# Attention with three query and key buffers and one copy for both heads, in a fused attention, dense and routed-experts kernel

## What was changed

Queries and keys get three buffers (`QKS`); their loads are made for the pair three ahead, and the values' for the next pair; a pair's store is issued after the loads of the pair behind it. The 4 batches are all written out, without a loop. The transposed probabilities of a group's two heads go to one PSUM tensor of two banks (`ps_t`), `transposes` makes both units behind `attend`, and ScalarE copies both with one instruction in the odd slot. In the experts the slots of phase 1 have a table of their own, and the comparison of rows with slot numbers is made in two halves, each with its semaphore count.

```diff
+QKS = 3
@@ SyncE
-            def batch(b, last):
-                for pr in range(PAIRS):
-                    i = pr % 2
-                    more = not (last and pr >= PAIRS - 2)
-                    if more:
-                        sp.wait_ge(s_scores, UNITS * b + 4 * (pr + 1))
-                        load_q(PAIRS * b + pr + 2, i)
-                        load_k(sp, PAIRS * b + pr + 2, i)
-                        sp.wait_ge(s_pv, UNITS * b + 4 * (pr + 1) + SEED)
-                        load_v(PAIRS * b + pr + 2, i)
-                    sp.wait_ge(s_x0, GROUPS * b + 2 * (pr + 1) + SEED)
-                    sp.dma_start(x0_d[pr, :, bass.ds(b, 1), :].rearrange("p b s -> p (b s)"), x02[i])\
-                        .then_inc(s_x0out[i], 16)
+            for pair in range(B * PAIRS):
+                if pair + QKS < B * PAIRS:
+                    sp.wait_ge(s_scores, 4 * (pair + 1))
+                    load_q(pair + QKS)
+                    load_k(sp, pair + QKS)
+                if pair:
+                    if pair + 1 < B * PAIRS:
+                        sp.wait_ge(s_pv, 4 * pair + SEED)
+                        load_v(pair + 1)
+                    store(pair - 1)
+            store(B * PAIRS - 1)
@@ all engines of the attention
-            for j in range(UNITS):
-                slot(0, j, lambda lag, j=j: j >= lag)
-            with engine.Fori(1, B) as b:
+            for b in range(B):
                 for j in range(UNITS):
-                    slot(b, j, lambda lag: True)
+                    slot(b, j, lambda lag, b=b, j=j: b > 0 or j >= lag)
@@ TensorE
             def transposes(b, x):
-                j = x % UNITS
-                w, kw = kind(j)
-                pe.wait_ge(s_norm, UNITS * b + x + 1 + SCORES)
-                pe.wait_ge(s_ptcopy, UNITS * b + x + 1)
-                for t in range(TQ):
-                    last = nc.tensor.transpose(ps_t2[j % 2][0:kw, t * w:(t + 1) * w], probs2[j % 2][0:w, t, 0:kw],
-                                               identf[0:w, 0:w])
-                last.then_inc(s_pt, 1)
+                w, kw = kind(x % UNITS)
+                pe.wait_ge(s_ptcopy, GROUPS * b + x // 2)
+                for h in range(2):
+                    pe.wait_ge(s_norm, UNITS * b + x + h + 1 + SCORES)
+                    for t in range(TQ):
+                        last = nc.tensor.transpose(ps_t[0:kw, h, t * w:(t + 1) * w],
+                                                   probs[(x + h) % PROBS][0:w, t, 0:kw], identf[0:w, 0:w])
+                    last.then_inc(s_pt, 1)
@@
             def slot(b, j, run):
-                if run(0) and j % 2 == 0:
+                if j % 2:
+                    return
+                if run(0):
                     scores(b, j)
+                if run(LAG_PV):
+                    attend(b, j - LAG_PV)
                 if run(LAG_T):
                     transposes(b, j - LAG_T)
-                if run(LAG_PV) and j % 2 == 0:
-                    attend(b, j - LAG_PV)
@@ ScalarE
-                act.wait_ge(s_pt, UNITS * b + x + 1 + SEED)
+                act.wait_ge(s_pt, UNITS * b + x + 2 + PROBS)
@@
-                nc.scalar.activation(pt4[j % PTS][0:kw, 0:TQ * w], ps_t2[j % 2][0:kw, 0:TQ * w], ACT.Copy)\
+                nc.scalar.activation(pt2[j // 2 % 2][0:kw, :, 0:TQ * w], ps_t[0:kw, :, 0:TQ * w], ACT.Copy)\
                     .then_inc(s_ptcopy, 1)
@@
                 if run(LAG_OUT) and j % 2 == 1:
                     attended(b, j - LAG_OUT)
-                if run(LAG_T):
-                    copy_transposed(b, j - LAG_T)
+                if run(LAG_COPY) and j % 2 == 1:
+                    copy_transposed(b, j - LAG_COPY)
                 if run(0):
                     exponentials(b, j)
@@ experts
-                        at += SHORT_QUOTAS[slot] if slot >= FIRST_ROWS else 0
+                        at += FIRST_QUOTAS[slot]
@@
-                pe.wait_ge(s_who, k + 1)
@@
                 for c in range(NB):
+                    if c % (NB // 2) == 0:
+                        pe.wait_ge(s_who, 2 * k + 1 + c // (NB // 2))
@@
-                V.tensor_tensor(rowhot[:], over(row[:], SB), across(slots[:], SB), ALU.is_equal).then_inc(s_who, 1)
+                for first in (0, NB // 2):
+                    part = slice(first, first + NB // 2)
+                    V.tensor_tensor(rowhot[:, part], row[:, part].unsqueeze(2).to_broadcast([P, NB // 2, SB]),
+                                    slots[:].unsqueeze(1).to_broadcast([P, NB // 2, SB]), ALU.is_equal).then_inc(s_who, 1)
@@
-FIRST_ROWS = 7
+FIRST_QUOTAS = [0, 0, 0, 0, 4, 0, 2, 5, 1, 8, 1, 5, 1, 4, 3, 9]
```

87 lines of the change are left out of this document (46 added, 41 removed).

## What the kernel has to compute

```python
# attention: batch 4, heads 8, sequence 576, head_dim 64
scores = scale * np.matmul(q, k.transpose(0, 1, 3, 2))
mask_local = (rel >= 0) & (rel < 32)                      # heads 0-3
mask_strided = (rel >= 0) & (pos_k % 32 == pos_q % 32)    # heads 4-7
attn = softmax(np.where(mask, scores, -1e9)); x = attn @ v
# dense: 2304 tokens, 512 -> 2048 -> 512
h = x @ w_in; x = (h * np.cos(h)) @ w_out
# routed experts: 8 experts, 288 tokens each, 512 -> 1024 -> 512
# tokens go to experts in order of falling logit, first come first served,
# until an expert has 288; one expert fills after the other
out[mask_e] = np.maximum(x[mask_e] @ w1[e], 0.0) @ w2[e]
```

## Where the time went without the edit

| | |
|---|---|
| time, median of 3 runs | 909.1 us (903.34 to 911.06) |
| time of the profiled execution | 910.14 us |
| span of the profiled execution | 908.3 us |
| mean granted TensorE clock | 0.946 |
| TensorE busy | 825.4 us (91%) |
| weight loads of TensorE | 733.2 us (81%) |
| VectorE busy | 582.3 us (64%) |
| ScalarE busy | 459.7 us (51%) |
| GpSimd busy | 210.6 us (23%) |

### Its profile

The page is one execution under the profiler, slowest core; times in us unless marked ns, Lnnn a source line. Parts: engine busy times, 40 slices in busy tenths (PEclk is TensorE's granted clock), DMA queues, the critical chain, the costliest instruction groups (busy, mean ns, idle before and its releaser), DMA issues. The chain is left out here.

```text
span 908.3 us, 16946 instructions
## 1 busy us (share of the span) xinstructions
PE 825.4 (91%) x6075; PEld 733.2 (81%) x6075; DVE 582.3 (64%) x1463; ACT 459.7 (51%) x1073; POOL 210.6 (23%) x259
## 2 busy tenths in 40 slices
PE   6778879999999999999999997259799999999995
PEld 4556659989989899999999896148688888889995
DVE  4775758877786786786786765657566666664121
ACT  5886976655555554655555552022335253353461
POOL 3553201241241251151241210010020211202211
PEclk9986989999999999999999999559799999999998
DMA  5777533565565566556645532186586595966970
GB/s 162 255 257 252 190 113 105 175 215 189 192 207 205 185 198 213 192 189 214 222 161 186 178 137 82 48 309 228 150 300 234 191 345 188 313 222 231 360 246 26
DMA packets 73859, 183.14 MB, mean 202 GB/s; under 512 B 7056, under 2 KB 26000, under 8 KB 73792
## 3 DMA queue, kind: packets, MB, share of 16 engines
q1 hardware_dynamic: 49648, 96.19, 30.7%
q0 software_dynamic: 24000, 85.73, 28.3%
q10 hardware_dynamic: 144, 0.31, 0.1%
HBM read 134.50 MB, written 47.71 MB: 201 GB/s over the span
## 5 line engine op out<-in xcount | busy, mean ns | idle before, releaser
L781 ACT ACTIVATE d_angle<-d_angle 128x384 f32<-128x384 f32 x96 | 50.5, 526 | 153.7 <-DVE d_angle L709 153.7
L650 PE MATMUL d_x<-k_w_hi,d_gh 128*128 128x512 f32 x288 | 114.4, 397 | 0.3 <-DVE d_gl L719 0.3
L651 PE MATMUL d_x<-k_w_hi,d_gl 128*128 128x512 f32 x288 | 114.4, 397 | 0.0
L652 PE MATMUL d_x<-k_w_lo,d_gh 128*128 128x512 f32 x288 | 113.9, 396 | 0.0
L705 DVE TENSOR_SCALAR d_turns<-d_h 128x384 int32<-128x384 f32 x96 | 53.2, 555 | 69.4 <-PE d_h L633 69.0
L586 POOL DMA_DIRECT2D w_low<-k_raw x64 | 36.5, 570 | 258.1 <-DVE k_raw L749 258.1
L719 DVE TENSOR_TENSOR d_gl<-d_angle,d_gh 128x384 fp32r<-128x384 f32 x96 | 68.5, 714 | 31.7 <-ACT d_gh L790 28.2
L633 PE MATMUL d_h<-k_xh,k_w_hi 128*128 128x384 f32 x384 | 83.6, 340 | 1.7 <-PEq L134 1.7
L1418 ACT ACTIVATE k_w_hi<-k_raw 128x1024 fp32r<-128x1024 f32 x64 | 67.3, 1051 | 34.7 <-DMA k_raw<-in_w 34.7
L633 PE MATMUL d_h<-k_xh,k_w_lo 128*128 128x384 f32 x384 | 83.4, 339 | 0.0
L633 PE MATMUL d_h<-k_xl,k_w_hi 128*128 128x384 f32 x384 | 83.2, 339 | 0.0
(11 more groups left out here) (191 smaller groups left out, 1818.6 us busy)
## 6 DMA issues: line engine op xcount, KB each, us to landing
k_raw<-in_w POOLq DMA_DIRECT2D x64, 512.0 KB, 5.1
w_low<-k_raw POOLq DMA_DIRECT2D x64, 512.0 KB, 3.0
k_raw<-in_w SPq DMA_DIRECT2D x64, 512.0 KB
k_w_lo<-w_low SPq DMA_DIRECT2D x64, 512.0 KB, 5.5
a_v<-in_vW SPq DMA_DIRECT2D x16, 384.0 KB, 3.1
a_q<-in_qT SPq DMA_DIRECT2D x16, 288.0 KB, 5.1
x<-k_plain SPq DMA_DIRECT2D x16, 288.0 KB, 3.0
x_rows<-d_xs SPq DMA_DIRECT2D x18, 256.0 KB, 2.1
```

The source lines that it names most:

```text
L650: nc.tensor.matmul(ps_x[m][:], gh[f % GR][:, g], wh[1][:, w], start=f == 0, stop=False)
L651: nc.tensor.matmul(ps_x[m][:], gl[f % GR][:, g], wh[1][:, w], start=False, stop=False)
L652: last = nc.tensor.matmul(ps_x[m][:], gh[f % GR][:, g], wl[1][:, w], start=False, stop=f == FC - 1)
L781: nc.scalar.activation(angle[i][:], angle[i][:], ACT.Abs).then_inc(s_abs, 1)
```

## Expected

Attention bound by ScalarE at full clock, TensorE at half clock, disturbed by late keys; TensorE bounds 613 to 900 us. Profiled 910.1 less 9.8 (attention) and 0.7 (comparison) gives 899.6 us; range 893 to 908, 8 times in 10.

## Measured

The edit saved 1.3% of the run time.

| | before | after |
|---|---|---|
| median of the runs | 908.2 us (903.3 to 911.1, 4 runs) | 895.4 us (894.7 to 897.5, 4 runs) |
| time of the profiled execution | 910.14 us | 897.52 us |
| span | 908.3 us | 895.7 us |
| mean granted TensorE clock | 0.946 | 0.961 |

The ratio of the times is 0.987, with a 95% interval from 0.982 to 0.992: faster by 1.3%.

A forecast was written before the change was run, and what follows sets the result against it.

The forecast's parts named there:

- The disturbance goes: Attention: earlier loads, covered by two pairs of work, remove late keys and half-clock intervals, about 17 us except the start's cost.
- The bare wait: ScalarE in the attention: exponentials wait 0.28 us per group for the bias, uncovered; period 3.40 us against 3.16.
- The sum for the attention: 28 intervals of 3.40 us, 4.7 for the first, 5.5 for the last two: 105.4 for 115.2, 9.8 us less.
- the first interval: Start of the attention, between the first two result copies: stays at half clock, 4.7 us.
- the same, and lasting: slower than before: Rival, attention: half clock lasts, 4.7 us per interval; over 1% slower from fifteen, 936 us with all 28; chance 0.07.
- The halves: First expert: nine small matmuls run under the second half of the rows-to-slot comparison, saving 0.7 us.
- The first expert's rows: Experts' routing: handling the first expert's gathered rows at another step gains nothing, taken as zero.
- the twelve transposes need not wait: First expert: the gather has landed by the new place, about 601.0 us, so its transposes start without waiting.
- the fifth count: Second routing phase: comes between 0.8 us earlier and 1.0 later; more than 1 us off means wrong.
- The cover kept: Rival, attention: the wait for the bias is covered, period stays 3.16 us, 6.7 us less again: 893 us; chance 0.13.
- Loads late as before: Rival, attention: loads come no earlier in effect, only the lost cover's 6.7 us remains: 916 us; chance 0.05.
- A few half-clock intervals: Rival, attention: three or four intervals at half clock, 1.3 us each: 904 to 905 us; chance 0.20 for 903 to 909.

The follow-up runs named there:

- e3: The changed kernel with two buffers of queries and keys in place of three, new order of loads kept: 896.9 us, ratio to the kernel before 0.987.
- e4: The kernel before with all four batches of the attention written out and nothing else: 908.3 us, ratio to the kernel before 1.000.
- e1: The changed kernel with a copy and PSUM bank per head and the old order on TensorE again: 889.9 us, ratio to the kernel before 0.978.
- e11: The changed kernel, single copy kept, with both heads' transposes ahead of the product with the values on TensorE: 951.9 us, ratio to the kernel before 1.049.
- e9: The changed kernel with two copies and old TensorE order, two query and key buffers, three value buffers loaded a pair earlier: 891.1 us, ratio to before 0.983.
- e10: The changed kernel with two copies and old TensorE order, two buffers of queries and keys, two of values: 891.9 us, ratio to before 0.984.
- e12: The changed kernel with the result copy in even slots, three value buffers and two of queries and keys: 892.6 us, ratio to before 0.984.
- e7: The changed kernel with the copy of a finished group's result moved to the even slots on ScalarE: 894.9 us, ratio to before 0.985.
- e5: The changed kernel with the first expert's gathered rows at their old step of routing phase 1: 896.7 us, ratio to before 0.988.
- e6: The changed kernel with the comparison of rows and slot numbers in one instruction again: 895.3 us, ratio to before 0.986.
- e2: The changed kernel with two buffers of queries and keys and the old order of loads and stores: 902.4 us, ratio to before 0.992.
- e8: The changed kernel with a copy per head, the product with the values still ahead of the transposes on TensorE: 898.9 us, ratio to before 0.989.

## Looking back

### Why the prediction was right, point by point

**The disturbance goes.** Right in effect: no late keys, clock at 1.00 until 118 us. The reason was half right. The prediction gave it to three buffers and the reordered loads together, and to two pairs of work as cover; e3 shows that the order does it alone, with one pair less. It also named the store as what held the keys back, where SyncE stood mostly at the wait for the products. Unrolling at nothing: right (e4, 1.000).

**The bare wait.** Right, and this was the part that kept the forecast from being 6 us lower. Predicted 0.28 us per group and a period of 3.40; measured 0.32 and 3.38. Its cost of 0.24 per interval was measured by e1, together with TensorE's order, as 0.22. The double copies took 747 and 659 ns in the mean (forecast 690 to 780, so the local ones come out just below):

```profile
L441 ACT ACTIVATE a_pt<-a_probsT 108x648 f32<-108x648 f32 x16 | 12.0, 747 | 1.0 <-PE a_probsT L328 1.0
L441 ACT ACTIVATE a_pt<-a_probsT 128x576 f32<-128x576 f32 x16 | 10.6, 659 | 0.4 <-PE a_probsT L328 0.4
```

**The sum for the attention.** Forecast 9.8 us less, measured 11.7. The terms: 28 intervals 94.7 for 95.2 (0.5); the last two 5.8 for 5.5 (0.3 the other way); the first copy 0.3 earlier; and the first interval, 3.31 for 4.7 us, 1.4 of the 1.9. That term was mis-sized. I had put it at the half clock, as in the kernel before, and here TensorE got the full clock earlier: its three transposes take 0.74 us at the half clock and 0.47 at the full one. (The rise is read from these durations; the clock column of the view of stretches reads 1.00 from 8 us on in both traces.)

```profile
16.94 0.74 PE L323 MATMUL a_probsT<-k_identf,a_probs 96*128 96x96 f32 x3
...
21.61 0.74 PE L323 MATMUL a_probsT<-k_identf,a_probs 96*128 96x96 f32 x3
23.48 0.47 PE L323 MATMUL a_probsT<-k_identf,a_probs 96*128 96x96 f32 x3
```

That is the kernel before; the changed one:

```profile
16.13 0.89 PE L328 MATMUL a_probsT<-k_identf,a_probs 96*128 96x96 f32 x6
18.75 0.47 PE L328 MATMUL a_probsT<-k_identf,a_probs 96*128 96x96 f32 x3
```

I took TensorE's new order for the cause, and e11 was to show it. It doesn't: e9 and e10, whose transposes stand as before, have the full clock by 18.6 and 17.8 us, and e12, whose order is that of e7, only by 23.4, where e7 had it by 19.2. The time of that rise changes from one profile to the next, by up to 5 us, and is worth 1.4 us. It changes with the attention's code untouched, too: e5 and e6 differ from the changed kernel in the experts alone, and their first six transposes take 1.22 us where the row above has 0.89, their first intervals 4.13 and 3.51 us where it has 3.31. So part of these 1.4 us is the luck of the profiled execution.

**What the prediction left out.** It described that `attend` moves ahead of both transposes and put no price on it. e11 shows that the single copy depends on that move: without it the kernel is 4.9% slower than before. The rival "the same, and lasting: slower than before" (936 us) had the right picture, swinging clock and all, but its argument, that it takes a late load, is refuted: in e11 no load is late. That it didn't happen in the changed kernel was not for the reason given: there the forecast was lucky in an order on TensorE that it hadn't weighed.

**The halves**: 0.66 for 0.7, by the trace of e6; its time doesn't show them. **The first expert's rows**: taken at zero, and the end of the span shows 0.2 lost. But the step "the twelve transposes need not wait" was wrong in the profiled execution, by the 1.89 us shown, and the fifth count came 21.8 us behind the token numbers where it had been 20.1: 1.7 later, outside of the -0.8 to +1.0 of the sum, and a sign by which the prediction had called itself wrong (more than 1 us off). In the nine other kernels with the new steps it was 19.3 to 20.6, inside of the sum. The landing of the gather varies, and the earlier place stands nearer to it. And zero may be too little for this part: e5 and e6 point to a gain of about 1 us, which isn't shown.

**The rivals.** The cover kept (893): no, the wait is there in every group. Loads late as before (916): no. Its price was wrong too: e2 is that case, old loads with the slower group, and took 902.4 us, 14 less, because only 3.5 us of waits for keys and one fall of the clock were left. Adding 6.7 us to the time of before counts a loss that the slower kernel mostly doesn't have. A few half-clock intervals (904): not in the changed kernel; e2 and e10 show how they can come behind a late load, and e11 that they come without one.

### What to carry to other kernels

When two copies are made one, ask first what stood between the instructions that now follow each other: here a copy of 0.34 us hid the 0.3 us way over VectorE and back, and merging saved hardly 0.05 and bared 0.3 per group. A stage that loses time to late transfers and the clock behind them is mended at the queue first (no wait for later work ahead of a load whose buffer is free), before a buffer is added. Its parts can't be priced alone: the slower loop had fewer late loads here (3.5 us for 7.4). On an engine that works in order, look at what stands behind an instruction that waits: with the single copy, the product whose operands were ready had to stand ahead of the transposes (the other order cost 56 us); with two copies that same place cost 9 us (e8), since there another engine was waiting for the transposes.

### What the runs showed of the hardware

- A wait of 1.0 us of TensorE, with the DMA engines full, was followed by 10 us at a granted clock of 0.54 (e10); but 0.3 and 0.6 us waits (e9, e12) and one of 1.5 us (e1) were followed by no fall. In the kernel before, one of 1.59 us (30.09) was followed by none and one of 0.48 (100.57) by a fall to 0.50 at 101 us. Which waits cost the clock isn't settled; their length alone doesn't tell.
- The clock can swing with no late load at all: seven rises and falls in e11.
- By the times of the transposes the full clock was first there between 16 and 23 us of the span (e11 aside), for nearly the same instructions, and not at the same time for the same ones: 0.89, 1.22 and 1.22 us for the six transposes from 16.1 us on in three traces with one attention (changed kernel, e5, e6).
- Merging hardly helps ScalarE here: a copy of 324 columns held it for 0.34 us, one of 648 (at 64.61 us in the group shown) until the exponentials at 65.25, 0.64 us, where two of the former are 0.68.
- The gather's rows landed up to 5.6 us behind the start of its last issue (584.12 to 589.71).
